# Two-way attention that loads its inputs in both orders, scores a whole group in 512-row products, and reads the slots of all heads in one product

## The chip, the cores and the metric

The kernel runs on one core of a Trainium2 chip. A core has TensorE (PE in the rows), VectorE (DVE), ScalarE (ACT), GpSimd (POOL) and SyncE (SP), which here only issues transfers. The engines run their own programs and meet at semaphores. The metric is the device time of one execution in microseconds (us).

## The reference

```
x: (B, H, S, D) = (8, 8, 512, 64), state: (8, 8, 32, 64)
scores  = x @ state^T / 8;  a  = softmax over the 32 slots; xread = a  @ state
scores2 = state @ x^T / 8;  a2 = softmax over the 512 rows; sread = a2 @ x
rows = concat(xread, sread) by batch, heads side by side: 8 * 544 rows of 512
y = (silu(rms(rows) @ w_gate) * (rms(rows) @ w_val)) @ w_out          # inner width 1536
then an expert layer: rows with y @ w_skip > 0 go to the best of 8 experts, the others stay
```

Every large product is made of a high and a low part of each operand, three products in all.

## The kernel before, in words

The work is in three stages. First comes a **start**: the attention of batch 0 and the splitting of the first twelve weight blocks into high and low parts. Then a loop over `t` = 0 to 8 runs the first dense layer on one batch at a time (`t` = 8 is the 256 slot rows of all batches); between its products stand 20 **slots**, into which each engine puts small steps for the batch after. Last comes the expert layer, which the change does not touch.

One batch's attention is done in two **groups** of four heads. The 64 columns of a pair of heads make 128 rows of a transposed operand. Before the change a group goes through eight segments (`seg` 0 to 7), one to a slot: PE turns the group's states (`sd`, block-diagonal: four heads of 32 slots by 64) and its rows (`xa`) with identity products (L337, L340, L345); makes scores by row, eight products of 64 columns (L353); turns them (L360); turns the scaled exponentials over rows (`e2`, L365) and the normalised exponentials over slots (L371); reads the slots, one head at a time: for each head four products with 32 columns of weights and 64 moving columns (L377); and reads the rows with `sd` (L384). ACT copies out of PSUM and takes exponentials; DVE takes maxima, sums, reciprocals and scales.

In the loop, `up(t, 0, f)` and `up(t, 1, f)` are 12 products each (L420 to L422) into `ps_g` and `ps_v`, and `down(t, f)` is 12 (L438 to L440). For step `f` PE runs `up` 0, slot 2f-3, `up` 1, `down(f-1)`, slot 2f-2. `up(t, 0, f+1)` waits until DVE has multiplied `ps_g` (`gmul`, L914, after ACT's sigmoid L667), and `up(t, 1, f+1)` until it has multiplied `ps_v` (`hmul`, L920). Slots run on ACT and DVE in the same program order as these. Group 0 of the next batch has slots 0 to 7, group 1 slots 8 to 15; squares for the RMS norm come in slot 16 (ACT, L628 and L630), their power on POOL (L1238), the scaling of rows in slot 17 (DVE, L858). DVE's slots also hold the 36 products of the router scores of the batch before (`product`, L937), by the table `LOGITS_IN_SLOT`.

At `t` = 0 the slots also split the remaining weight blocks: SP loads a block into one of three staging buffers (`y`, L1330), ACT rounds it (`weight_high`, L653), DVE takes the rest (`weight_low`, L903). `load_block(b)` waits until block b-3 is done. SP issues all loads and stores in one order: inputs of batch 0, constants, eight blocks, inputs of batch 1, the slot rows' store, and more blocks. At slot 3 of `t` = 0 it issues the router rows (`wrb`, L1338 and L1339).

Slot reads are collected in `sr` (32 rows by 512), squared, scaled and stored in `slot_rows`; for `t` = 8 they are loaded back into `xn`, already scaled.

Of the kernel before, what the change touches and what calls it, by code (L numbers as in the profile page):

```python
# [9 lines left out]
ALU = mybir.AluOpType  # L10
# [7 lines left out]
ATT_PE = ["sd", "x0", "x1", "s", "st", "a2t", "a1t", "srp", "xr0", "xr1"]  # L18
ATT_ACT = ["sd", "x1", "s", "e2", "e1", "a2", "xr0", "xr1"]
ATT_DVE = ["x0", "m2", "n2", "m1", "sub", "eps2", "r2", "a2", "s1", "eps1", "r1", "a1", "a1t", "sr"]  # L20


def build(nc, x, state, w_gate, w_val, w_out, rms_g, w_skip, w_router, w1, w2, router_rows, out):
    B, H, S, DH = x.shape
    NS = state.shape[2]
# [40 lines left out]
    with top:  # L66
# [44 lines left out]
        def bank(name):  # L111
# [15 lines left out]
                 for i in range(2)]  # L127
        ss = sb(mlp, "ss", [P, CH + 1])
# [5 lines left out]
        xa = sb(early, "xa", [P, CH, GW])  # L134
        sd = sb(early, "sd", [P, GW])
        sdt = sb(early, "sdt", [P, NP, P])
        sr = sb(early, "sr", [NS, D])
        xa2 = sb(early, "xa2", [P, CH, GW])
        sd2 = sb(early, "sd2", [P, GW])
        xat2 = sb(early, "xat2", [P, NP, S])  # L140
        sc2 = sb(early, "sc2", [P, S])
        group_inputs = [(xa, sd), (xa2, sd2)]
        group_bufs = [(sdt, xat, soft[:, 0, :], soft[:, 1, :], *stats[0], ps_a, ps_b),
                      (hraw[:, 0:GW].rearrange("p (m k) -> p m k", m=NP), xat2, sc2[:, :], y[:, NW, 0:S],
                       *stats[1], ps_o[0], ps_o[1])]
# [53 lines left out]
        att_ld = [sem(f"att_ld{g}") for g in range(G)]  # L199
# [4 lines left out]
        slot_st = sem("slot_st")  # L204
# [25 lines left out]
        def at_pe(n, step):  # L230
            return n * len(ATT_PE) + ATT_PE.index(step) + 1

        def at_act(n, step):
            return n * len(ATT_ACT) + ATT_ACT.index(step) + 1

# [67 lines left out]
        N_SEG = 8  # L303
# [8 lines left out]
        def slot_part(slot):  # L312
            return slot // N_SEG, slot % N_SEG

# [8 lines left out]
        def pe_program(pe):  # L323
            def att(n, g, seg, together=False):
                xa, sd = group_inputs[g]
                sdt, xat, scf, e2, st_m, st_s, st_2, ps_a, ps_b = group_bufs[g * together]
                sc = scf.rearrange("p (c m) -> p c m", c=CH)
                at_t, a2_t = xat[:, 0, :], xat[:, 1, :].rearrange("p (c m) -> p c m", c=CH)
                if seg == 0:
                    if n and g == 0:  # L330
                        pe.wait_ge(xt_lo, k_at(n - 1, KD - 1))
                    elif g and not together:
                        pe.wait_ge(att_act[0], at_act(n, "xr1"))
                        pe.wait_ge(att_dve[0], at_dve(n, "sr"))
                    pe.wait_ge(att_ld[g], (n + 1) * 2 * HG * 16)
                    for m in range(NP):
                        last = pe.transpose(ps_a[:, m * P:(m + 1) * P], sd[:, m * P:(m + 1) * P], ident[:, :])  # L337
                    last.then_inc(att_pe[g], 1)
                    for c in range(CH):
                        last = pe.transpose(ps_b[:, c * P:(c + 1) * P], xa[:, c, 0:P], ident[:, :])  # L340
                    last.then_inc(att_pe[g], 1)
                elif seg == 1:
                    pe.wait_ge(att_act[g], at_act(n, "sd"))
                    for c in range(CH):
                        last = pe.transpose(ps_a[:, c * P:(c + 1) * P], xa[:, c, P:2 * P], ident[:, :])  # L345
                    last.then_inc(att_pe[g], 1)
                elif seg == 2:
                    pe.wait_ge(att_dve[g], at_dve(n, "x0"))
                    pe.wait_ge(att_act[g], at_act(n, "x1"))
                    W2 = PR * NS  # L350
                    for c in range(CH):
                        for m in range(NP):
                            last = pe.matmul(ps_b[:, c * P + m * W2:c * P + (m + 1) * W2],  # L353
                                             xat[:, m, c * P:(c + 1) * P], sdt[:, m, m * W2:(m + 1) * W2],
                                             start=True, stop=True)
                    last.then_inc(att_pe[g], 1)
                elif seg == 3:
                    pe.wait_ge(att_act[g], at_act(n, "s"))
                    for c in range(CH):
                        last = pe.transpose(ps_a[:, c * P:(c + 1) * P], sc[:, c, :], ident[:, :])  # L360
                    last.then_inc(att_pe[g], 1)
                elif seg == 4:
                    pe.wait_ge(att_dve[g], at_dve(n, "a2"))
                    for c in range(CH):
                        last = pe.transpose(ps_b[:, c * P:(c + 1) * P], e2[:, c * P:(c + 1) * P], ident[:, :])  # L365
                    last.then_inc(att_pe[g], 1)
                elif seg == 5:
# [100 lines left out]
            def front(t):  # L468
                up(t, 0, 0)
                if t == B:  # L470
                    rows_turned(t - 1)
# [1016 lines left out]
```

## Time and profile before

| | us |
|---|---|
| median of three runs (1379.94 to 1383.93) | 1383.88 |
| profiled execution, its own time | 1383.77 |
| span of its trace | 1382.2 |
| PE busy | 1315.8 |
| DVE busy | 708.5 |
| ACT busy | 454.7 |

The own time is the span and 1.6 us around it. PE is busy for 95% of the span. The start takes 62 us until PE runs `up(0, 0, 1)`; each batch of the loop takes 117 us while there is attention in its slots; the change of stage between the loop and the expert layer lies near 1037 to 1074 us.

### The profile page before, as it was taken

To read this page: it belongs to the slowest core of one execution; us is meant where nothing else is said; L and a number is where in the kernel's file an instruction comes from. 1 tells how busy PE (TensorE), PEld (TensorE's weight loads), DVE (VectorE), ACT (ScalarE), POOL (GpSimd) and SP (SyncE) were. 2 spreads that over 40 slices of the span, in tenths; PEclk is the share of its full clock that TensorE was granted. 3 is DMA by queue.
4 is the path that set the end of the run, shared out by engine and by line. 5 is a ranking of instruction groups with operands and counts; after the bars stand their busy time and mean duration, and the time that the engine had idled before them with its cause. 6 is when DMAs were issued, how large, how long until landed. Compare 5 with 4: busy or idle time off the path is not lost.

```text
span 1382.2 us, 20602 instructions
## 1 busy us (share of the span) xinstructions
PE 1315.8 (95%) x6752; PEld 1098.9 (80%) x6753; DVE 708.5 (51%) x1598; ACT 454.7 (33%) x748; POOL 90.3 (7%) x119
## 2 busy tenths in 40 slices
PE   5699999999999999999999999999994999999996
PEld 4587888888888888888888888888993788888885
DVE  4455446646645654564665466465436522543424
ACT  3444332433343233334234324212313411441322
POOL 0000000010010010001001000101010011111111
PEclk8899999999999999999999999999996999999998
DMA  3544421231242133124214221312368622534521
GB/s 79 164 137 137 141 92 49 79 107 46 61 136 67 47 91 123 51 59 145 62 46 121 81 62 46 124 61 64 120 210 286 234 61 68 176 108 143 182 68 27
DMA packets 88295, 143.83 MB, mean 104 GB/s; under 512 B 44863, under 2 KB 44863, under 8 KB 88096
## 3 DMA queue, kind: packets, MB, share of 16 engines
q1 hardware_dynamic: 77920, 118.82, 27.5%
q0 software_dynamic: 6560, 17.23, 3.7%
q10 hardware_dynamic: 3744, 6.84, 1.8%
q8 instruction: 43, 0.70, 0.2%
q14 instruction: 28, 0.23, 0.1%
HBM read 109.91 MB, written 37.28 MB: 106 GB/s over the span
## 4 chain that ended last, share of the span: by engine, by line
PE 84%; DMA 6%; DVE 3%; issue 2%; SPq 2%; ACT 2%; ACTq 1%; DVEq 0%; POOL 0%; POOLq 0%
PE ps_g L420 7%; PE ps_v L420 6%; PE ps_v L422 6%; PE ps_g L422 6%; PE ps_v L421 6%; PE ps_g L421 6%; PE ps_o L438 6%; PE ps_o L440 6%; PE ps_o L439 6%; PE ps_o L565 2%; PE ps_o L567 2%; PE ps_o L566 2%; PE ps_b L377 2%; PE ps_b L353 2%; DMA xres<-sorted_rows 1%
## 5 line engine op out<-in xcount | busy, mean ns | idle before, releaser
L914 DVE TENSOR_TENSOR hraw<-ps_g,hraw 128x512 f32<-128x512 f32 (+1 forms) x108 | 71.5, 662 | 210.8 <-ACT hraw L667 210.8
L420 PE MATMUL ps_g<-weights_sb 128*128 128x512 f32 (+1 forms) x432 | 170.3, 394 | 2.0 <-DVE hraw L914 2.0
L420 PE MATMUL ps_v<-weights_sb 128*128 128x512 f32 (+1 forms) x432 | 171.2, 396 | 0.0
L422 PE MATMUL ps_v<-weights_sb 128*128 128x512 f32 (+1 forms) x432 | 164.6, 381 | 0.0
L422 PE MATMUL ps_g<-weights_sb 128*128 128x512 f32 (+1 forms) x432 | 164.2, 380 | 0.0
L421 PE MATMUL ps_v<-weights_sb 128*128 128x512 f32 (+1 forms) x432 | 163.7, 379 | 0.0
L421 PE MATMUL ps_g<-weights_sb 128*128 128x512 f32 (+1 forms) x432 | 163.6, 379 | 0.0
L674 ACT ACTIVATE h_hi<-hraw 128x512 fp32r<-128x512 f32 (+1 forms) x108 | 65.7, 608 | 293.3 <-DVE hraw L920 293.3
L438 PE MATMUL ps_o<-weights_sb,h_hi 128*128 128x512 f32 x408 | 160.6, 394 | 0.1
L937 DVE SCALAR_TENSOR_TENSOR product<-y,wrb 128x512 f32<-128x512 f32 x252 | 160.1, 683 | 0.0
L440 PE MATMUL ps_o<-weights_sb,h_lo 128*128 128x512 f32 x408 | 159.0, 390 | 0.0
L439 PE MATMUL ps_o<-weights_sb,h_hi 128*128 128x512 f32 x408 | 159.0, 390 | 0.0
L667 ACT ACTIVATE hraw<-ps_g 128x512 f32<-128x512 f32 (+1 forms) x108 | 62.0, 574 | 240.0 <-PE ps_g L422 234.9
L922 DVE TENSOR_TENSOR h_lo<-hraw,h_hi 128x512 fp32r<-128x512 f32 (+1 forms) x108 | 71.6, 663 | 72.9 <-ACT h_hi L674 72.9
L920 DVE TENSOR_TENSOR hraw<-ps_v,hraw 128x512 f32<-128x512 f32 (+1 forms) x108 | 71.0, 658 | 52.9 <-PE ps_v L422 52.6
L420 PEld LDWEIGHTS ps_g<-weights_sb 128*128 128x128 f32 x432 | 81.6, 189 | 17.1 <-DVE hraw L914 2.5
L422 PEld LDWEIGHTS ps_v<-weights_sb 128*128 128x128 f32 x432 | 81.8, 189 | 16.4
L422 PEld LDWEIGHTS ps_g<-weights_sb 128*128 128x128 f32 x432 | 81.5, 189 | 16.2
L420 PEld LDWEIGHTS ps_v<-weights_sb 128*128 128x128 f32 x432 | 81.9, 190 | 14.4 <-DVE hraw L920 1.0
L421 PEld LDWEIGHTS ps_v<-weights_sb 128*128 128x128 f32 x432 | 82.1, 190 | 13.9
L421 PEld LDWEIGHTS ps_g<-weights_sb 128*128 128x128 f32 x432 | 81.7, 189 | 13.5
L440 PEld LDWEIGHTS ps_o<-weights_sb,h_lo 128*128 128x128 f32 x408 | 76.6, 188 | 16.1
(243 smaller groups left out, 2089.8 us busy)
## 6 DMA issues: line engine op xcount, KB each, us to landing
weights_sb<-wo_split SPq DMA_DIRECT2D x96, 512.0 KB, 3.6
raw_sb<-in_moe_w SPq DMA_DIRECT2D x18, 512.0 KB, 5.1
xa<-in_x SPq DMA_DIRECT2D x64, 128.0 KB, 2.1
out<-y SPq DMA_DIRECT2D x8, 1024.0 KB, 6.0
xr<-sorted_rows ACTq DMA_DIRECT2D x26, 257.0 KB, 2.8
sorted_rows<-xres SPq DMA_DIRECT2D x8, 771.0 KB, 7.0
xres<-sorted_rows POOLq DMA_DIRECT2D x24, 257.0 KB, 3.0
wo_split<-weights_sb SPq DMA_DIRECT2D x12, 512.0 KB, 3.3
```

The costliest lines, as they stand in the source:

```text
L420: pe.matmul(ps[:, 0:w], whi, xhi, start=(k == 0), stop=False)
L421: pe.matmul(ps[:, 0:w], whi, xlo, start=False, stop=False)
L422: last = pe.matmul(ps[:, 0:w], wlo, xhi, start=False, stop=(k == KD - 1))
L438: pe.matmul(ps_o[c][:, :], hhi, whi, start=(f == 0), stop=False)
L439: pe.matmul(ps_o[c][:, :], hhi, wlo, start=False, stop=False)
L440: last = pe.matmul(ps_o[c][:, :], hlo, whi, start=False, stop=(f == FC - 1))
L667: act.activation(hraw[:, 0:w], ps_g[:, 0:w], ACT.Sigmoid).then_inc(sig, 1)
L674: act.activation(h_s[0][:, f % 2, 0:w], hraw[:, 0:w], ACT.Copy).then_inc(h_hi_done, 1)
L914: dve.tensor_tensor(hraw[:, 0:w], ps_g[:, 0:w], hraw[:, 0:w], ALU.mult).then_inc(gmul, 1)
L920: dve.tensor_tensor(hraw[:, 0:w], ps_v[:, 0:w], hraw[:, 0:w], ALU.mult).then_inc(hmul, 1)
L922: dve.tensor_tensor(h_s[1][:, f % 2, 0:w], hraw[:, 0:w], h_s[0][:, f % 2, 0:w], ALU.subtract).then_inc(h_lo_done, 1)
L937: dve.scalar_tensor_tensor(out=product[:, n % 2, :], in0=y[:, c, 0:D], scalar=1.0, in1=wrb[:, e, :], op0=ALU.mult, op1=ALU.mult, accum_out ...
```

## The change

The host hands over `x` and `state` in two orders each: `x_rows` (row by row, all heads side by side), `x_cols` (transposed), `state` and `state_cols`. The scores of a group are now made transposed, 128 slots by 512 rows, by two accumulated products with 512 moving rows (`st`); four identity products give the order by row (`nat`). All turns of inputs are gone. The slots of four heads are read by four products of 256 columns (`srp`), whose 32x64 diagonal blocks ACT copies out with the softmax scale (four small copies). Exponentials over rows are no longer scaled on DVE. A group takes six segments, in slots 0 to 6 and 7 to 13, with none in slots 3 and 10.

```diff
-ATT_PE = ["sd", "x0", "x1", "s", "st", "a2t", "a1t", "srp", "xr0", "xr1"]
+ATT_PE = ["st", "nat", "a2t", "a1t", "srp", "xr0", "xr1"]
+ATT_PE_0 = ["st", "nat", "a1t", "xr0", "xr1", "a2t", "srp"]
...
-        SLOT_OF_SQ, SLOT_OF_NORM = 2 * N_SEG, 2 * N_SEG + 1
-        SLOT_OF_PICK, SLOT_OF_RANK = 2 * N_SEG - 1, 2 * N_SEG
-        LOGITS_IN_SLOT = (0, 4, 4, 0, 1, 3, 3, 4, 1, 4, 4, 0, 1, 3, 4)
+        SLOT_OF_SQ, SLOT_OF_NORM = len(SEG_AT), len(SEG_AT) + 1
+        SLOT_OF_PICK, SLOT_OF_EXP, SLOT_OF_RANK = 12, 13, 14
+        LOGITS_IN_SLOT = (3, 2, 2, 4, 3, 4, 4, 3, 2, 2, 4, 3)
...
+                    for m in range(NP):
+                        last = pe.matmul(ps_a[:, :], sdt[:, m, :], xt_in[:, m, :], start=(m == 0), stop=(m == NP - 1))
...
-                    for j in range(HG):
-                        for c in range(CH):
-                            last = pe.matmul(ps_b[0:NS, j * DH:(j + 1) * DH], a2_t[:, c, j * NS:(j + 1) * NS],
-                                             xa[:, c, j * DH:(j + 1) * DH], start=(c == 0), stop=(c == CH - 1))
+                    for c in range(CH):
+                        last = pe.matmul(ps_c[:, 0:GW], a2[:, c * P:(c + 1) * P], xa[:, c, :],
+                                         start=(c == 0), stop=(c == CH - 1))
...
+                    for j in range(HG):
+                        rows = slice(j * NS, (j + 1) * NS)
+                        act.activation(srs[g][rows, :], ps_c[rows, j * DH:(j + 1) * DH], ACT.Copy,
+                                       scale=st_2[rows, 3:4]).then_inc(att_act[g], 1)
...
+                    if k == 0:
+                        pe.wait_ge(att_nrm, c_at(t, c))
...
-            for b in range(2 * KD):
+            for b in range(N_FIRST - KD):
                 load_block(b)
             load_att(1)
-            store_slots(0)
-            for b in range(2 * KD, N_FIRST - KD + 2):
+            for b in range(N_FIRST - KD, N_FIRST - KD + 2):
                 load_block(b)
             for b in range(2 * KD, N_FIRST - KD):
                 store_split(b)
+            store_slots(0)
```

Batch 0 runs in another order: both groups' rows are read before their slots, and the slot reads (`srp`) stand between the first `up` products of `t` = 0. Four weight blocks are split among the attention of batch 0 and eight after it (before: eight and four). The slot rows are stored unscaled; for `t` = 8 they are squared and scaled like the other rows, in slots 14 to 16 of `t` = 7, and SP loads them back at slot 1 of `t` = 7.

PE at the start, before: `ps_a`, `ps_b` hold group 0, `ps_o` group 1.

```order
L337 MATMUL ps_a<-ident,sd 128x128 x2
L340 MATMUL ps_b<-ident,xa 128x128 x4
...
L353 MATMUL ps_b<-sdt,xat 128x64 x8
...
L360 MATMUL ps_a<-ident,soft 128x128 x4
...
L365 MATMUL ps_b<-ident,soft 128x128 x4
...
L371 MATMUL ps_a<-ident,soft 128x128 x4
...
L377 MATMUL ps_b<-xa,xat 32x64 x16
...
L384 MATMUL ps_a<-sd,xat 128x256 x2
```

The same place now, up to the slot read of group 0.

```order
L334 MATMUL ps_a<-xt_in,sdt 128x512 x2
L334 MATMUL ps_o<-xt_in,sdt 128x512 x2
L339 MATMUL ps_b<-ident,soft 128x128 x4
...
L349 MATMUL ps_b<-ident,xat 128x128 x4
...
L365 MATMUL ps_b<-sd,soft 128x256 x2
...
L344 MATMUL ps_o<-ident,soft 128x128 x4
...
L388 MATMUL ps_a<-ident,xn 128x128 x4
...
L355 MATMUL ps_o<-xa,xat 128x256 x4
```

The three input turns and the small products are gone, and the slot read moved from ahead of the row read to behind the turned batch.

ACT in `t` = 0 before, from slot 0 to the sigmoid behind slot 4: L595 copies turned states, L667 is the sigmoid, L674 the rounding of the hidden rows, L602 the copy of scores, L605 and L608 the exponentials.

```order
L595 ACTIVATE sdt<-ps_a 128x256
L653 ACTIVATE weights_sb<-y 128x512 x2
L667 ACTIVATE hraw<-ps_g 128x512
...
L602 ACTIVATE soft<-ps_b 128x512
...
L605 ACT_TABLE_LOAD
L605 ACTIVATE soft,st_t<-ps_a,st_t 128x512
L608 ACTIVATE soft<-soft 128x512
...
L667 ACT_TABLE_LOAD
L667 ACTIVATE hraw<-ps_g 128x512
```

And now, slots 0 and 1: L580 copies the scores, L583 and L587 are the exponentials, L655 the sigmoid.

```order
L580 ACTIVATE soft<-ps_a 128x512
L583 ACT_TABLE_LOAD
L583 ACTIVATE soft,st_t<-ps_a,st_t 128x512
L641 ACTIVATE weights_sb<-y 128x512 x2
L655 ACT_TABLE_LOAD
L655 ACTIVATE hraw<-ps_g 128x512
L587 ACT_TABLE_LOAD
L587 ACTIVATE xat<-xat 128x512
...
L655 ACT_TABLE_LOAD
L655 ACTIVATE hraw<-ps_g 128x512
```

The two exponentials of group 0 stand on both sides of a sigmoid, so that four table loads stand where two stood. In group 1 no sigmoid lies between them.

SP behind the first weight blocks, before and now.

```order
L1330 DMA y<-in_moe_w_val 128x512 x4
L1321 DMA xa<-in_x 128x4x64
L1323 DMA sd<-in_state 32x64
...
L1335 DMA slot_rows<-sr 32x512
L1330 DMA y<-in_moe_w_out 128x512 x4
L1330 DMA y<-in_moe_w_gate 128x512 x2
L1345 DMA wo_split<-weights_sb 128x1024 x4
```

```order
L1325 DMA y<-in_w_out 128x512 x4
L1307 DMA sdt<-in_state_cols 64x32 x4
L1309 DMA xt_in<-in_x_cols 128x2x512
...
L1318 DMA xa<-in_x_rows 128x4x256
L1325 DMA y<-in_w_gate 128x512 x2
L1343 DMA wo_split<-weights_sb 128x1024 x4
L1332 DMA slot_rows<-sr 32x64 x8
```

The inputs of batch 1, now 20 transfers, moved behind four more blocks, and eight small stores stand where one stood.

## Rows read from the trace of the kernel before

**Rows 1.** The page, part 2: tenths of 40 slices of the span.

```profile
PE   5699999999999999999999999999994999999996
PEclk8899999999999999999999999999996999999998
```

**Rows 2.** Busy time by stretch: start, `t` = 0, one later batch, stage change.

```profile
core 0: us, PE busy (x) PEld busy (x) DVE busy (x) ACT busy (x) POOL busy (x), PEclk, DMA share, GB/s
0.00:62.37 62.37, 33.29 (x197) 27.98 (x198) 26.50 (x55) 25.32 (x48) 4.07 (x20) 0.81 0.41 110
62.37:186.00 123.63, 121.77 (x624) 100.71 (x625) 59.00 (x102) 50.94 (x90) 1.53 (x2) 1.00 0.45 145
316.32:433.36 117.04, 117.04 (x610) 97.54 (x610) 67.22 (x170) 40.33 (x67) 5.97 (x6) 1.00 0.28 83
1037.00:1074.00 37.00, 15.42 (x70) 11.83 (x68) 23.91 (x65) 13.57 (x18) 2.54 (x3) 0.66 0.84 291
```

**Rows 3.** Chain of waits: start us, length us; one group's segments, `t` = 1.

```profile
306.97 0.22 PE ps_a L337 x2
307.18 0.44 PE ps_b L340 x4
...
316.32 1.73 PE ps_b L353 x16
318.05 0.28 PE ps_g L420
...
335.96 1.90 PE ps_b L377 x32
337.86 0.43 PE ps_g L420
...
340.81 0.86 PE ps_a L384 x4
```

**Rows 4.** Timeline of the start: start us, length us, engine, line.

```profile
7.27 0.66 PE L337 MATMUL ps_a<-ident,sd 128*128 128x128 f32 x2 [7.27 <-DMA sd<-in_state]
7.73 1.06 PE L340 MATMUL ps_b<-ident,xa 128*128 128x128 f32 x4
...
39.93 0.60 ACT L617 ACTIVATE xn<-ps_o 128x512 f32<-128x512 f32 x1 [0.27 <-PE ps_o L384]
...
46.19 1.05 POOL L1238 TENSOR_TENSOR ss<-ss,minus_half 128x4 f32<-128x4 f32 x1 [42.13 <-DVE ss L854]
...
49.63 1.09 PE L405 MATMUL ps_a<-ident,xn 128*128 128x128 f32 x4 [9.73 <-DVE xn L858]
...
55.15 0.75 DVE L908 SCALAR_TENSOR_TENSOR weights_sb<-ps_b,gain,weights_sb 128x512 fp32r<-128x512 f32 x1
```

**Rows 5.** Timeline, the end of the start.

```profile
59.70 1.28 ACT L667 ACT_TABLE_LOAD   x1
...
60.99 0.60 ACT L667 ACTIVATE hraw<-ps_g 128x512 f32<-128x512 f32 x1
61.62 0.69 DVE L914 TENSOR_TENSOR hraw<-ps_g,hraw 128x512 f32<-128x512 f32 x1 [1.22 <-ACT hraw L667]
```

**Rows 6.** Transfers issued up to 90 us: count, size, median us to landing.

```profile
y<-in_moe_w_gate SPq DMA_DIRECT2D x9, 256.0 KB, 3.0
```

**Rows 7.** Who waited for whom, 62.4 to 190 us: total, times, longest.

```profile
ACT weights_sb L653 <- DMA y<-in_moe_w_out: 7.5, 1, 7.5
PE ps_a L384 <- DVE sr L849: 1.1, 1, 1.1
```

**Rows 8.** Timeline of SP and ACT in `t` = 0.

```profile
91.53 0.43 SPq L1339 DMA_DIRECT2D wrb<-in_router_rows  x1
...
102.94 0.63 ACT L653 ACTIVATE weights_sb<-y 128x512 fp32r<-128x512 f32 x1 [7.48 <-DMA y<-in_moe_w_out]
```

**Rows 9.** Groups by line and shape, batch at 316 to 433 us.

```profile
L937 DVE SCALAR_TENSOR_TENSOR product<-y,wrb 128x512 f32<-128x512 f32 x37 | 23.6, 683 | 0.0
L667 ACT ACT_TABLE_LOAD x3 | 3.8, 1283 | 0.1
```

More of the change, by code:

```diff
@@ L197, in build @@
         logit_done = sem("logit_done")
[L199 removed]
+        att_ldt = [sem(f"att_ldt{g}") for g in range(G)]
+        att_ldx = [sem(f"att_ldx{g}") for g in range(G)]
         att_pe = [sem(f"att_pe{g}") for g in range(G)]
@@ L338, in att @@
                     last.then_inc(att_pe[g], 1)
+                elif seg == "nat":
+                    pe.wait_ge(att_act[g], at_act(n, "sc"))
                     for c in range(CH):
-                        last = pe.transpose(ps_b[:, c * P:(c + 1) * P], xa[:, c, 0:P], ident[:, :])
+                        last = pe.transpose(ps_b[:, c * P:(c + 1) * P], sc[:, c, :], ident[:, :])
                     last.then_inc(att_pe[g], 1)
-                elif seg == 1:
-                    pe.wait_ge(att_act[g], at_act(n, "sd"))
-                    for c in range(CH):
[L345 to L367, printed above, removed]
-                    pe.wait_ge(att_dve[g], at_dve(n, "a1"))
@@ L435, in down @@
                     pe.wait_ge(y_cp, c_at(t - 1, CH - 1))
+                elif f == 0:
+                    for g in range(G):
+                        pe.wait_ge(att_act[g], at_act(0, "sr3"))
                 for c in range(chunks_of(t)):
@@ L477, in pe_program @@
             pe.wait_ge(pool_set, N_SET)
-            for seg in range(N_SEG):
+            for seg in ("st", "nat", "a1t", "xr", "a2t"):
                 for g in range(G):
@@ L604, in att @@
+                ps_c = ps_o[2 + g] if together else ps_a
+                if seg == "st":
+                    act.wait_ge(att_pe[g], at_pe(n, "st"))
+                    act.activation(scf, ps_a[:, :], ACT.Copy).then_inc(att_act[g], 1)
+                elif seg == "e2":
                     act.wait_ge(att_dve[g], at_dve(n, "n2"))
-                    act.activation(e2[:, :], ps_a[:, :], ACT.Exp, bias=st_2[:, 1:2], scale=SCALE,
+                    act.activation(e2, ps_a[:, :], ACT.Exp, bias=st_2[:, 1:2], scale=SCALE,
@@ L690, in front @@
                 gate(t, 0)
+                if t == 0:
+                    for g in range(G):
+                        att(0, g, "srp", together=True)
                 hidden(t, 0)
                 gate(t, 1)
-            for seg in range(N_SEG):
+            for seg in ("st", "e2", "nat"):
                 for g in range(G):
                     att(0, g, seg, together=True)
-                if seg >= 3:
-                    weight_high(seg - 3)
+                if seg != "st":
+                    weight_high(0 if seg == "e2" else 1)
+            weight_high(2)
+            for g in range(G):
+                att(0, g, "xr", together=True)
             squares(0)
-            weight_high(5)
-            weight_high(6)
-            weight_high(7)
+            for g in range(G):
+                att(0, g, "a2t", together=True)
+            weight_high(3)
             act.wait_ge(const_ld, 3 * 16)
@@ L705, in act_program @@
                 split_in(0, k)
-            for b in range(2 * KD, 2 * KD + FB):
+            for b in range(KD, N_FIRST - KD):
                 weight_high(b)
@@ L1079, in dve_program @@
                 split_in(0, k)
-            for b in range(2 * KD, 2 * KD + FB):
+            for b in range(KD, N_FIRST - KD):
                 weight_low(b)
@@ L1261, in pool_program @@
             roots(0)
-            for t in range(B - 1):
+            for t in range(B):
                 roots(t + 1)
```

309 lines of the change are left out of this document (160 added, 149 removed).

## The prediction

> **What bounds the kernel now.** I read the slices first: PE is busy at nine tenths or more almost everywhere, at the full granted clock, except in the first two slices and in one at three quarters of the span [rows 1]. Then the busy time by stretch [rows 2]: the start has 33.3 us of PE in 62.4; t = 0 has 121.8 in 123.6, so it stands still for only 1.9 us; a later batch has 117.0 in 117.0, while DVE has 67 and ACT 40. The stage change (1037 to 1074 us) is transfers and follows the loop's end. So in the loop each microsecond of PE work removed is a microsecond gained, as long as DVE, ACT and the loads stay hidden; in the start it is the chain through all engines; behind the loop nothing changes but its date. The sum is made against the profiled execution's own time, 1383.8 us (span 1382.2 and 1.6 around it), which is the median of the runs too.
>
> **PE work of one group in the loop.** Before [rows 3]: turning the states 0.22; turns of four blocks 0.44 each, five of them (L340, L345, L360, L365, L371) 2.20; scores L353 1.73; slot read L377 1.90; row read L384 0.86 for each PSUM bank, 1.73. Sum 7.78 us.
> The row x4 for two products shows that each fp32 product is two instructions; 0.86/4 = 0.215 us for 256 moving columns is 0.84 ns a column. The same row prices the new forms. st: two products, four instructions of 512 columns, 4 x 0.43 = 1.72. srp: four products of 256 columns, eight instructions, 8 x 0.215 = 1.72. nat, a2t and a1t: 3 x 0.44 = 1.32. xr as before, 1.73. Sum 6.49, so 1.29 less. The small score products before paid 1.73/16 = 0.108 us for 64 columns, twice the rate by columns, so that the new form, which streams twice the columns in all, costs the same. The gain is in the turns (1.10 us: three of inputs, the states' among them, by 0.22 and 2 x 0.44) and in the slot read (0.18).
> One more piece: the first product behind the slot read takes 0.43 us where one elsewhere takes 0.23, and behind the scores 0.28 [rows 3]. The slot read is the one segment with 32 columns of weights; with 128 I expect the usual 0.23, another 0.20 gone (bounds 0 and 0.25). Each group saves 1.49 us. Batches 1 to 7 are done in the loop, 14 groups: **-20.9 us** (bounds -18.1 and -21.6). A batch falls from 117.04 to about 114.1 us.
>
> **What must stay hidden in a batch.** DVE loses a copy of 0.61, a scaling of about 0.4 and a small copy in each group, about 2.7 us a batch. ACT loses two copies and gains four small ones a group, about even, and gains two table loads of 1.28 us [rows 9] in group 0, because the sigmoid lies between its two exponentials. I follow the tightest place, from the moment T at which slot 0 begins. PE: st to 1.7, up to 4.5, nat, up and down to 10.4, a2t, up to 13.6, up and down to 19.1, a1t, up to 22.3. ACT and DVE: copy 2.35, maximum and sign 3.15, exponential 4.5, table and sigmoid 6.4, gate product 7.1, maximum and difference 8.4, second exponential 9.0 (its table load fits before), two router products (0.62 each by the pace of [rows 9]'s line, 0.68 long) 9.6, hidden product 10.3, low part 11.6, sums and scaling 13.8, two more router products 15.0, gate 15.7, four router products 18.2, hidden product 18.9. Every PE wait comes later than its release; the smallest gap is at up(t, 1, 4), 22.3 and a slot read of 1.7 against 18.9, and at up(t, 0, 3), 10.8 against 7.1. So I cost the added tables at nothing, with 3.4 us of cover; beyond that each microsecond counts seven times. The inputs of the batch after (20 issues of about 0.5 us, by the 0.43 of [rows 8] and some 0.08 between two; 10 us) now start at slot 13 and stand ahead of the load of down block 11. That block is needed some 32 us after slot 13 and would land after about 18. The store of the slot rows, eight issues or 4 us, is followed by a load not needed until the next batch. Both cost nothing.
> Here the Trainium skill speaks against the change: "ScalarE: Activation LUTs", section "Rules for kernel authors", asks to do all functions of one table set before switching, and its section "What ACT_TABLE_LOAD costs" puts a switch at 1.28 us and a drain of 1.38. The row agrees with the 1.28 [rows 9]; the sigmoid of 60.99 begins 1.29 us after the load's start at 59.70 [rows 5], so this trace shows no drain behind a load. By the page's figure the four drains of the chain above would make it 5.5 us later, an estimate from that page, PE would wait 2.1 us a batch, and the sum would end near 1373; rival C has the mechanism, priced by rows.
>
> **The start.** Before: the last rows of batch 0 are copied to xn at 40.53, PE turns them from 49.63, the last split ends at 55.90 [rows 4], the gate product at 62.31 [rows 5], and up(0, 0, 1) starts at 62.37.
> After, to the copy of xn: five issues of 0.5 us from 1.66 and a landing of 3.0 [rows 6] give st at 7.1 (before 7.27). PE starts slow: four turns took 0.85 us there (chain pace of the 1.06 us row at 7.73, rows 4) and take 0.44 later. So two st of 3.4 each end at 14.0. Copy, maximum and sign of group 1: 15.4. DVE then waits for block 0, whose load now stands behind 23 issues (13.3 + 3.0, ACT 0.6): done at 17.8. Maxima and differences of two groups 2.6: 20.4; exponential, block 1: 22.3; sums and scaling of two groups 3.8: 26.1; block 2 and the copy of group 0: 27.3. PE reads the rows of two groups, slow at first: 5.6, to 32.9, and ACT's copy to 33.6: 6.9 us earlier than before. Then four squares 3.0, mean 0.2, one power of 1.05 instead of two (the row's 1.05 and a second of about 0.5), and turning that begins behind the first scaled chunk: the first turn is complete at 40.0, before 50.7. Splitting takes 5.2 as before: 45.2, that is 10.7 earlier.
> Given back: now eight blocks follow instead of four. Three wait in their buffers (done at 45.9, 46.5, 47.2); each of the others is loaded when the one three before it is done, 2.9 us and 1.3 for ACT and DVE: 50.3 to 51.5 for blocks 7 to 9, 10 and 11 by 55.1. Table load, sigmoid and product (1.28, 0.6, 0.7): 57.1 against 62.3, **-5.2 us**. The slot reads of batch 0 lie in PE's wait for block 7 and behind up(0, 1, 0), to 54.7, and cost nothing if PE has its full clock by then; at the lower of its levels (1.2 instead of 2.4 GHz, as in the start's rows) they and up end at 59, which takes 2 back. Bounds -9 and -1.5.
>
> **t = 0.** SP has to issue the inputs of batch 1 from 54.7 to 65, then blocks 12 and 13 (landed 68.6), four stores, eight small stores to 71.5, and blocks 14 and 15 (landed 75). Slots 0 and 1 stand at 65.6 and 70.0 on PE, and PE needs these splits only by hmul of f = 2, at 79.0 against a release at 78.3. The router rows (2.4 MB) hold up the next down block: before, their issue at 91.5 and ACT's end of waiting at 102.94, 7.5 us [rows 7, 8], cost PE 1.1 [rows 7]. After, they are issued near 86.3, and the block lands near 97.7. ACT then rounds it, waits for DVE, rounds the hidden rows and only then copies the rows of group 0 out: 101.5. PE, faster now, comes to slot 7 at 99.3 and waits for that copy (att_act of group 0): 2.2 us. Against 1.86 before [rows 2]: **+0.4 us**, bounds -1.9 (no wait) and +8 (each of the three places late by two or three).
>
> **Sum.** 1383.8 - 20.9 - 5.2 + 0.4 = 1358.1 us. The three terms' bounds added would give 1351 to 1372.
>
> **Rivals.**
> A, the loop's small gain is partly spent on waits at t = 0 and in slots 0 to 3 of each batch. For it: 0.7 us of cover at t = 0, and the longer ACT chain. Against: 3.4 us of cover later, DVE at 57% [rows 2]. A wait of 1 us a batch and 6 more at t = 0 give 1371.
> B, it doesn't do what it says on PE: a 512-column instruction costs more than twice a 256-column one, or the saved turns come back as gaps between segments. For it: no 512-column fp32 product is in this trace. Against: time goes by columns for 256 [rows 3]. With 1.49 us lost again in each of 14 groups only the start remains: 1379.
> C, slower: the added table loads come onto PE's path. Place: the chain from st's copy to the hidden product of f = 3, in every batch. Its price by rows, if nothing in it overlaps: four loads behind their waits instead of beside them, 4 x 1.28 = 5.1, and the seven router products of slots 0 to 2 ahead of DVE's steps instead of beside ACT's, 7 x 0.62 = 4.3 [rows 9]. That is 9.4 late with 3.4 of cover: PE waits 6.0 us in each of seven batches, 42 us: 1400. It beats the gain once the chain is 7.1 us late. Against: the sigmoid's load at 59.70 starts straight behind the work before it [rows 5], and DVE's order has attention ahead of the router products.
> D, more than forecast: st warm from the first group, blocks landing faster, no wait in t = 0: 1350.
>
> **How the numbers follow.** Forecast (1351 to 1366) 0.73; A 0.15; B 0.05; C 0.03; D 0.04. The range runs from 1350 to 1371: below lies half of D, above half of A, B and C, some 0.17 together. A difference of 0.3%, 4 us, is about what a measurement of this kernel can tell from none. Faster by more than that: forecast, A, D and most of B, 0.95; within it 0.02; slower 0.03.
>
> **What would show it.** In the profile after, a batch of the loop should take 114.1 us with PE idle near zero; 115.5 or more with waits on gate or hidden products speaks for A or C, and without them for B. st should read 1.7 us for four instructions, srp 1.7, and the first product behind srp 0.23. up(0, 0, 1) should start near 57, its predecessor being ACT and DVE on block 11. In t = 0 a wait of about 2 us should stand before the st of group 1 in slot 7, on ACT's copy of xn. A stage change that is not 37 us long, or an expert layer of other length than before, would make the sum wrong in a part that I took as fixed.

## The result and the profile after

The median fell from 1383.5 to **1359.4 us** (1357.0 to 1361.5), a ratio of 0.983 with a 95% interval of 0.981 to 0.986. The profiled execution took 1358.8 us of its own time (span 1356.6): 24.9 less than before, where the sum had said 25.7. The total is right; three of its parts are not, as dates on PE in both traces show. A date of a segment is the end of the product ahead of it, and the last row holds what the own time has around the span.

| stretch on PE | before | after | gained | forecast |
|---|---|---|---|---|
| to `up(0, 0, 1)` | 62.37 | 59.43 | 2.9 | 5.2 |
| from there to slot 0 of `t` = 1 | 127.55 | 125.84 | 1.7 | 2.6 |
| six batches, `t` = 1 to 6 | 702.24 | 682.38 | 19.9 | 17.9 |
| `t` = 7 and 8, to PE's last product of the loop | 145.1 | 146.6 | -1.5 | 0 |
| behind the loop | 346.5 | 344.6 | 1.9 | 0 |

(The forecast of 20.9 for seven batches is 2.98 each, one of them in `t` = 0, where 0.4 was taken off.)

The slices of the page look as in [rows 1]; busy time by stretch answers to [rows 2]. The rows are the start, `t` = 0 up to 175.61, one batch, and the stage change.

```profile
PE   3799999999999999999999999999993999999996
PEclk7799999999999999999999999999896999999998
```

```profile
0.00:59.43 59.43, 29.75 (x104) 21.11 (x106) 23.87 (x49) 23.35 (x45) 3.53 (x19) 0.80 0.31 92
59.43:175.61 116.18, 114.16 (x507) 92.73 (x508) 52.97 (x91) 53.83 (x98) 1.38 (x1) 0.99 0.57 188
185.27:299.00 113.73, 113.73 (x518) 93.14 (x517) 63.74 (x161) 42.40 (x71) 5.93 (x5) 1.00 0.27 85
1012.00:1049.00 37.00, 16.72 (x75) 12.71 (x74) 23.28 (x64) 12.60 (x16) 2.53 (x3) 0.68 0.84 292
```

A batch takes 113.73 us and PE is busy in all of it; the stage change is about as long as before (from PE's last product of the loop to its first one of an expert 23.0 us, before 23.3). The chain of waits for one group, against [rows 3] (start, length):

```profile
299.00 1.72 PE ps_a L334 x4
303.49 0.44 PE ps_b L339 x4
309.42 0.44 PE ps_a L344 x4
318.08 0.44 PE ps_b L349 x4
321.30 1.73 PE ps_a L355 x8
328.52 0.86 PE ps_b L365 x4
329.38 0.86 PE ps_a L365 x4
```

Each form costs what its columns said, 1.72 for `st` and 1.73 for the slot read. A product behind any of these segments is 0.23 us. Adding up segments and the longer products behind two of them before (0.43 and 0.28), a batch should fall by 2 x 1.54 = 3.08; it fell by 3.31. The last 0.23 stands in no segment: it is spread over the 432 instructions of `up` and `down` in a batch, about half a nanosecond on each.

The start, on a timeline (start, length, engine, line), against [rows 4, 5]:

```profile
8.25 3.66 PE L334 MATMUL ps_a<-xt_in,sdt 128*128 128x512 f32 x4 [8.25 <-DMA xt_in<-in_x_cols]
...
34.65 0.60 ACT L605 ACTIVATE xn<-ps_o 128x512 f32<-128x512 f32 x1 [0.27 <-PE ps_o L365]
...
38.26 1.05 POOL L1227 TENSOR_TENSOR ss<-ss,minus_half 128x4 f32<-128x4 f32 x1 [34.19 <-DVE ss L839]
...
56.12 0.63 ACT L641 ACTIVATE weights_sb<-y 128x512 fp32r<-128x512 f32 x1 [1.39 <-DMA y<-in_w_out]
56.76 1.28 ACT L655 ACT_TABLE_LOAD   x1
58.06 0.60 ACT L655 ACTIVATE hraw<-ps_g 128x512 f32<-128x512 f32 x1
58.55 2.60 ACT L598 ACTIVATE sr<-ps_o,st_t 32x64 f32<-32x64 f32 x8
58.69 0.69 DVE L901 TENSOR_TENSOR hraw<-ps_g,hraw 128x512 f32<-128x512 f32 x1 [1.22 <-ACT hraw L655]
59.43 0.79 PE L403 MATMUL ps_g<-weights_sb 128*128 128x512 f32 x1 [3.32 <-DVE hraw L901]
60.02 0.63 PE L404 MATMUL ps_g<-weights_sb 128*128 128x512 f32 x1
60.45 0.63 PE L405 MATMUL ps_g<-weights_sb 128*128 128x512 f32 x1
```

The steps are the forecast ones, each later than said: `st` at 8.25 (7.1), the last copy to xn done at 35.25 (33.6), block 11 split at 57.5 (55.1). PE has waited 3.32 us when `up(0, 0, 1)` begins, and the products that follow start 0.43 apart instead of 0.23: the granted clock from 59.43 to 62.80 is 0.51, the lower of the two levels.

SP's queue in `t` = 0 (start, length, issues; what came between two rows stands under them):

```profile
56.20 2.39 SPq L1307 DMA_DIRECT2D sdt<-in_state_cols  x4
...
67.15 1.16 SPq L1325 DMA_DIRECT2D y<-in_w_gate  x2
68.36 3.42 SPq L1343 DMA_DIRECT2D wo_split<-weights_sb  x4
71.82 5.57 SPq L1332 DMA_DIRECT2D slot_rows<-sr  x8
77.43 1.22 SPq L1325 DMA_DIRECT2D y<-in_w_gate  x2
...
90.15 0.43 SPq L1337 DMA_DIRECT2D wrb<-in_router_rows  x1
91.45 0.33 SPq L1325 DMA_DIRECT2D y<-in_w_out  x1
```

And where PE meets it, in slot 7 of `t` = 0:

```profile
101.97 0.63 ACT L641 ACTIVATE weights_sb<-y 128x512 fp32r<-128x512 f32 x1 [6.09 <-DMA y<-in_w_out]
...
105.11 0.59 ACT L605 ACTIVATE xn<-ps_a 128x512 f32<-128x512 f32 x1
...
105.75 1.98 PE L334 MATMUL ps_a<-xt_in,sdt 128*128 128x512 f32 x4 [1.63 <-ACT xn L605]
```

The wait named in the forecast is there, on the copy named, 1.6 us for 2.2. But it ends at 105.75 and not at 101.5: the whole of `t` = 0 runs four microseconds behind. One more wait, of 0.4 us, stands ahead of it, on the hidden product that needs block 14 (L907, released at 83.4).

### The profile page after: what moved, and what is told of

It reads as the page before. It is cut to its first block, busy times and chain, and to the rows that moved or that the text cites. A ratio compares the mean times of both kernels' runs of the same rounds, so it can differ in the third digit from the quotient of the medians.

```text
span 1356.6 us, 19195 instructions
## 1 busy us (share of the span) xinstructions
PE 1290.4 (95%) x6016; PEld 1062.8 (78%) x6017; DVE 682.8 (50%) x1539; ACT 470.4 (35%) x782; POOL 86.5 (6%) x112
## 4 chain that ended last, share of the span: by engine, by line
PE 85%; DMA 6%; DVE 2%; SPq 2%; issue 2%; ACT 1%; ACTq 1%; DVEq 0%; POOL 0%; POOLq 0%
PE ps_g L403 7%; PE ps_v L403 7%; PE ps_v L405 7%; PE ps_g L405 7%; PE ps_v L404 7%; PE ps_o L426 6%; PE ps_g L404 6%; PE ps_o L425 6%; PE ps_o L424 6%; PE ps_o L550 3%; PE ps_o L552 3%; PE ps_o L551 3%; PE ps_a L334 2%; PE ps_a L355 2%; PE ps_g L528 1%
## 5 line engine op out<-in xcount | busy, mean ns | idle before, releaser
L403 PE MATMUL ps_g<-weights_sb 128*128 128x512 f32 (+1 forms) x432 | 174.4, 404 | 3.3 <-DVE hraw L901 3.3
L405 PE MATMUL ps_g<-weights_sb 128*128 128x512 f32 (+1 forms) x432 | 165.6, 383 | 0.0
L404 PE MATMUL ps_g<-weights_sb 128*128 128x512 f32 (+1 forms) x432 | 165.0, 382 | 0.0
L655 ACT ACTIVATE hraw<-ps_g 128x512 f32<-128x512 f32 (+1 forms) x108 | 61.9, 573 | 207.8 <-PE ps_g L405 207.6
L907 DVE TENSOR_TENSOR hraw<-ps_v,hraw 128x512 f32<-128x512 f32 (+1 forms) x108 | 71.2, 659 | 83.7 <-PE ps_v L405 83.5
L403 PEld LDWEIGHTS ps_g<-weights_sb 128*128 128x128 f32 x432 | 82.9, 192 | 19.6 <-DVE hraw L901 3.7
L404 PEld LDWEIGHTS ps_g<-weights_sb 128*128 128x128 f32 x432 | 83.0, 192 | 16.3 <-issue 1.7
L405 PEld LDWEIGHTS ps_g<-weights_sb 128*128 128x128 f32 x432 | 82.6, 191 | 16.3
```

What stands on the lines that cost most here:

```text
L403: pe.matmul(ps[:, 0:w], whi, xhi, start=(k == 0), stop=False)
L404: pe.matmul(ps[:, 0:w], whi, xlo, start=False, stop=False)
L405: last = pe.matmul(ps[:, 0:w], wlo, xhi, start=False, stop=(k == KD - 1))
L655: act.activation(hraw[:, 0:w], ps_g[:, 0:w], ACT.Sigmoid).then_inc(sig, 1)
L907: dve.tensor_tensor(hraw[:, 0:w], ps_v[:, 0:w], hraw[:, 0:w], ALU.mult).then_inc(hmul, 1)
```

## The experiments

**Theory.** The loop is bound by PE's own work, so that any cut of it counts in full and nothing else counts below some 3.4 us of cover (the time by which a release comes ahead of PE's need). `t` = 0 is bound by SP's one queue (inputs of batch 1, eight small stores, blocks, router rows), so that a gain in the start is given back ahead of slot 7. **Rivals:** the added table loads are on PE's path; batch 0's new order is what gained; the time of `t` = 0 is set by ACT and DVE. All runs are the changed kernel with one edit, the last two with several. Unless a median stands with it, a number is read from its trace; the changed kernel's own dates are slot 0 of `t` = 0 at 69.51, slot 7 at 105.75, slot 0 of `t` = 1 at 185.27. How far single traces differ is shown by the five that share the changed kernel's start (its own, both exponentials together, router rows later, four and ten exponentials): `up(0, 0, 1)` stands at 59.43 to 61.58. Three of them share all of `t` = 0 as well (its own, four and ten exponentials): `up(0, 0, 1)` at 59.43, 59.87 and 60.71, slot 0 of `t` = 1 at 185.27, 185.78 and 185.61. The start's differences are mostly gone by then, as the theory says.

**Batch 0 in the loop's order.**

```diff
-ATT_PE_0 = ["st", "nat", "a1t", "xr0", "xr1", "a2t", "srp"]
+ATT_PE_0 = ATT_PE
...
-            for seg in ("st", "nat", "a1t", "xr", "a2t"):
+            for seg in ("st", "nat", "a2t", "a1t", "srp", "xr"):
```

> The changed kernel with batch 0 in the order of the loop: both slot reads ahead of the row reads, none between the first up products. Theory: the order takes both slot reads (3.4 us at the lower clock and some 2.3) off the chain to the squares of batch 0, so that with the old order the last copy to xn ends near 39.4 instead of 35.25 and up(0, 0, 1) starts near 63.5 instead of 59.4; total about 4 us more, 1363. Rival: the blocks split behind the turned batch bound the start in any order; then up(0, 0, 1) stays near 59.5 and the total near 1359.

Median 1359.9 us, the same; 1363 was expected. `up(0, 0, 1)` came at 61.09 (63.5 expected), 1.7 later than in the changed kernel's trace, and slot 0 at 71.21; slot 7 stood at 105.35 and slot 0 of `t` = 1 at 184.85, both earlier than with the new order. Its waits, 54 to 186 us, show that PE's wait ahead of slot 7 had shrunk from 1.6 to 0.2 us, and the one of 0.4 is gone:

```profile
PE ps_g L403 <- DVE hraw L893: 3.5, 1, 3.5
PE ps_v L403 <- DVE weights_sb L882: 1.7, 1, 1.7
PE ps_a L334 <- ACT xn L601: 0.2, 1, 0.2
```

So the new order is worth nothing in the total. Whether it gains in the start is open: 61.09 lies within the 59.43 to 61.58 of the traces with the new order.

**Slot reads by narrow weights.** The 32 weight columns of each head, its output in its own 32 partitions; before, all heads wrote to the first 32.

```diff
-                    for c in range(CH):
-                        last = pe.matmul(ps_c[:, 0:GW], a2[:, c * P:(c + 1) * P], xa[:, c, :],
-                                         start=(c == 0), stop=(c == CH - 1))
+                    for j in range(HG):
+                        for c in range(CH):
+                            last = pe.matmul(ps_c[j * NS:(j + 1) * NS, j * DH:(j + 1) * DH],
+                                             a2[:, c * P + j * NS:c * P + (j + 1) * NS],
+                                             xa[:, c, j * DH:(j + 1) * DH], start=(c == 0), stop=(c == CH - 1))
```

> The changed kernel with the slot read head by head again: 16 products with 32 columns of weights and 64 moving columns, each to its 32 partitions, instead of 4 of 256 columns. All else stays. Theory: the read takes 1.90 us instead of 1.73 and the product behind it 0.43 instead of 0.23, 0.37 a group, so a batch of the loop takes 114.47 instead of 113.73 and the total is 5.2 us more, 1364.5. Rival: the gap behind the read came from what stood in that slot, not from the narrow weights; then the product behind takes 0.23, a batch 114.07, the total 2.4 more.

Median 1359.2, where 1364.5 was expected. The chain:

```profile
323.77 1.32 PE ps_a L356 x32
325.09 0.43 PE ps_v L405
325.52 0.23 PE ps_v L406
```

The 0.43 behind narrow weights is back, so the step that gave it to them is shown. The read itself takes 1.32 us for 32 instructions, where the same count took 1.90 in [rows 3]: 41 ns each against 59. In the read's own code what differs is where the output lies; no run changed that alone in the kernel before. With the gap the pair costs 0.40 us a batch less than the changed kernel's, 113.33. `t` = 0 lost 2.9 for it: the second read of batch 0 ended later, SP's inputs for batch 1 wait for it (58.71 instead of 56.20), block 14 went out at 79.88, and PE waited 4.4 us for the hidden product behind it; for 4.8 us after that the granted clock was 0.50 and eleven products took 0.43. Slot 7 stood at 109.05.

**Both exponentials behind one table load.** The attention's steps of group 0 stand behind the sigmoid in the `nat` slot.

```diff
-                    att(t + 1, *SEG_AT[s])
-                    if SEG_AT[s][1] == "st":
+                    if SEG_AT[s][1] == "nat":
...
+                    att(t + 1, *SEG_AT[s])
```

> The changed kernel with ACT's exponential over the rows moved from the st slot to the nat slot of its group in the loop, so that no sigmoid lies between the two and two table loads a batch fall away. Theory: the loads are hidden, a batch stays at 113.7 us and the total within 1 us of 1359. Rival (the grouping rule): the two loads, 2.57 us a batch, lie on PE's path; then a batch falls towards 111.2 and the total by up to 18. In between: waits at t = 0 alone change, by 1 or 2 us.

Median 1358.3; the batch 113.73 us to the hundredth. The added loads cost nothing.

**Four and ten further exponentials on ACT** in slot 0 of `t` = 1 to 6, added work that nothing uses.

```diff
+                    if t and s == 0:
+                        for i in range(10):
+                            act.activation(xat[:, 1, :], soft[:, 0, :], ACT.Exp, scale=SCALE).then_inc(extra, 1)
+                            act.wait_ge(extra, (t - 1) * 10 + i + 1)
```

> The changed kernel with four more exponentials of 128x512 (0.65 us each, 2.6 in all) on ACT in slot 0 of t = 1 to 6, behind the first exponential of group 0. Theory: that place has 3.4 us of cover (hidden product of f = 2 done at 195.5 in the trace, needed at 198.9), so a batch stays at 113.73 us and the total at 1359. Rival: the added table loads have eaten the cover; then each of six batches takes up to 2.6 more, 16 in all.

> The same with ten more exponentials, 6.5 us. Theory: 3.4 us are covered and 3.1 show as PE's wait on the gate or hidden products of f = 2 in each of six batches: batch 116.9 instead of 113.7, total 19 more, 1378. Rival: the cover is larger (the DVE and ACT steps behind catch up) and the batch grows by less than 1.5; or there is none and it grows by 6.5, 39 in all.

Four (2.6 us) left the batch at 113.72, median 1357.0. Ten (6.5 us) gave 1384.7 (1378 expected), a ratio of 1.002 to the kernel before (1.001 to 1.004): the whole gain gone. Waits of PE, 180 to 900 us:

```profile
PE ps_g L404 <- DVE hraw L906: 16.6, 6, 2.8
```

6.5 less 2.8 makes 3.7 us of cover. The wait begins 10.9 us behind slot 0, at `up(t, 0, 3)`, for which the prediction had 10.8 against 7.1, also 3.7; the smallest gap named there, 3.4, is at another product. Batches took 117.17 and 118.38 by turns, 3.4 and 4.7 more. All six have the wait of 2.8. In the longer ones some eight products at 0.43 stand behind it; in the shorter ones the products keep 0.23, and `up(t, 1, 3)` loses another 0.4 us on the hidden product (202.39).

**Work in PE's wait of the start:** twelve products into a free bank.

```diff
+                    for _ in range(12):
+                        pe.matmul(ps_o[0][:, :], wg_s[0][:, 0, 0:P], xt_s[0][:, 0, :], start=True, stop=True)
```

> The changed kernel with 12 products into a free bank behind the slot read of group 1 in t = 0, where PE waits 3.3 us for the first gate product. Theory: that wait lets the clock fall, and the next 8 products take 0.43 us instead of 0.23; with PE kept busy the 12 products of up(0, 0, 1) take 2.8 us instead of 4.4 and the total is 1.6 us less, 1357. Rival: the lower clock there has nothing to do with the wait; then the products after 59.4 keep 0.43 and nothing is won.

Median 1359.0, where 1357 was expected. `up(0, 0, 1)` at 59.52, its products now at 0.23 and the granted clock 1.00; slot 0 at 67.98, 1.5 earlier. Of that 0.7 was left at slot 0 of `t` = 1 (184.57), since 2.3 us of waiting for the hidden product had taken its place.

**Eight blocks among the attention of batch 0, four behind** (as in the kernel before).

```diff
-            weight_high(2)
+            for b in range(2, 5):
+                weight_high(b)
...
-            weight_high(3)
+            for b in range(5, 2 * KD):
+                weight_high(b)
```

> The changed kernel with eight weight blocks split among the attention of batch 0 and four behind the turned batch, as before the change (it has four and eight). Theory: block 11 is done some 4 us earlier, so that up(0, 0, 1) starts at 56.2, straight behind the slot read of group 1, and PE keeps its full clock: slot 0 of t = 0 at 65 instead of 69.5. But up to slot 7 t = 0 goes at the pace of SP's issues, which start with the inputs of batch 1 at 56.2 in any case: slot 7 stays at 105 to 106 and the total within 1 us of 1359. Rival: PE's own chain sets t = 0; then all 4.5 us come through, slot 7 at 101.3, total 1354.5.

Median 1358.4. `up(0, 0, 1)` at 55.69, 3.7 earlier, at full clock. PE's waits from 54 to 186 us, and SP's block 14:

```profile
PE ps_v L403 <- DVE hraw L909: 3.7, 1, 3.7
PE ps_g L403 <- DVE hraw L903: 1.6, 1, 1.6
```

```profile
77.19 1.22 SPq L1330 DMA_DIRECT2D y<-in_w_gate  x2
```

Block 14 goes out where it did before (77.43), and slot 7 stands at 106.47. Slot 0 had been at 64.22, 5.3 us earlier. All of it is given back: PE waited 5.3 us, and behind the wait of 3.7 the granted clock was 0.50 to 88.5, where eleven products at 0.43 cost some 2 us more.

**The router rows at slot 13 instead of 3.**

```diff
-                    if s == 3:
+                    if s == 13:
```

> The changed kernel with the router rows (2.4 MB) issued at slot 13 of t = 0 instead of slot 3. Theory: the down block behind them lands 3 us after its issue instead of 10.5, ACT copies the rows of group 0 in time, and PE's wait of 1.6 us before the st of slot 7 goes: slot 7 at 104.1 or a little earlier, total 1.6 to 2 us less. Rival: the blocks themselves are late by SP's queue, and slot 7 stays at 105.

Median 1358.7. From slot 0 at 71.67 to slot 7 PE took 34.01 us, the pace of the loop, against 36.24. The date of slot 7, 105.68, proves nothing by itself, as this execution's start was 2 us late (SP's inputs at 57.98). ACT's copy does:

```profile
102.95 0.60 ACT L605 ACTIVATE xn<-ps_a 128x512 f32<-128x512 f32 x1 [0.27 <-PE ps_a L365]
```

It ended at 103.55 instead of 105.70, and it waited for PE, not PE for it. The wait is gone, and the router rows were its cause. With the late start, slot 0 of `t` = 1 at 184.93 shows little of it, and the 1.6 to 2 us expected of the total are not seen.

**SP's queue in another order.** The columns of batch 1 go out as soon as `st` of batch 0 has read the old ones, the rows last.

```diff
-            for b in range(N_FIRST - KD):
-                load_block(b)
-            load_att(1)
-            for b in range(N_FIRST - KD, N_FIRST - KD + 2):
+            for b in range(N_FIRST - KD + 2):
...
+                if b == KD - 1:
+                    load_cols(1)
...
+            load_rows(1)
```

> The change with SP's loads of batch 1 in another order: the columns (xt, the 512-column inputs) are issued behind block 3 and wait for the transposed scores (st) of batch 0 alone, the rows (in natural order) behind the w_out and first slot stores, in place of both standing ahead of blocks 12 and 13 and waiting for the slot reads of both groups (56.2 us in the trace of the change). Theory (SP's row of waits and issues sets the pace of t=0): block 14 is issued at 66 to 72 us instead of 77.4, the start of the blocks stays at about 59.4 us, the wait of 1.6 us ahead of slot 7 is gone or under 0.5, slot 7 starts at about 103.5 instead of 105.75, slot 0 of t=1 at about 183 instead of 185.3, and the whole takes about 2 us less than the change (1357). Rival (the pace of t=0 is ScalarE's or VectorE's, not SP's): block 14 comes earlier, slot 7 stays at 105 to 106, and the whole stays at 1359.

Median 1355.8, ratio 0.981 (0.979 to 0.983). Blocks 12 and 13 went out at 55.15 and block 14 at 72.64, 4.8 us earlier; ACT finds it landed, where it had waited 0.7 us, and PE's wait of 0.4 is gone. From slot 0 at 71.35 PE took 33.91 us to slot 7 and did not wait there either, but only because this start was late by 1.8 us. The router rows still held ACT's copy:

```profile
104.50 0.59 ACT L605 ACTIVATE xn<-ps_a 128x512 f32<-128x512 f32 x1
```

It ended at 105.09, 0.6 earlier than in the changed kernel, and PE's `st` began 0.05 behind it. Slot 0 of `t` = 1 stood at 184.66, also 0.6 earlier; two microseconds were expected.

The same copy ended between 104.8 and 106.2 in eight of the nine traces that have the router rows at slot 3 (107.57 in the run with narrow slot reads), whatever was done ahead of it. In seven of them `st` of slot 7 began within 0.06 us behind it.

**All three edits together** (SP's order, blocks early, router late).

> The same order of SP's loads, and with it both edits that were tried alone: eight of the first sixteen blocks are split inside the attention of batch 0 and four behind it (alone: first block product at 55.7 us, all given back ahead of slot 7), and the router's rows stand at slot 13 (alone: no wait at slot 7). Theory (each was given back to SP's pace alone): the first block product starts at about 56, slot 0 of t=0 at 65 to 66, slot 7 at 99.5 to 100, slot 0 of t=1 at about 179, six us earlier than in the change, and the whole takes 1352 to 1353. Rival (one more wait, of VectorE's low halves or of ScalarE's high halves, holds slot 7 where it is): slot 7 at 104 to 106 and the whole at 1358 to 1359.

Median **1348.4** (1352 to 1353 expected), ratio 0.977 (0.974 to 0.979). Start, `t` = 0 and `t` = 1 by stretch:

```profile
0.00:63.65 63.65, 37.42 (x141) 27.76 (x143) 26.82 (x54) 26.49 (x53) 3.53 (x19) 0.84 0.52 162
63.65:176.94 113.29, 113.29 (x513) 92.70 (x513) 53.29 (x91) 52.25 (x92) 1.39 (x1) 1.00 0.48 158
176.94:290.67 113.73, 113.73 (x517) 93.16 (x517) 63.74 (x161) 42.41 (x71) 5.93 (x5) 1.00 0.28 85
```

```profile
64.47 5.24 SPq L1338 DMA_DIRECT2D y<-in_w_gate  x2
```

Block 14 goes out 13 us earlier, the copy of group 0's rows ends at 95.51, and PE is busy in all of `t` = 0. `up(0, 0, 1)` stands at 55.12, slot 7 at 97.65, slot 0 of `t` = 1 at 176.94, 8.3 earlier: 5.9 ahead of slot 0, 2.2 of waits up to slot 7, 0.2 behind. Each edit alone moved that date by -0.6 to +0.5. PE meets SP's row of issues at two places, at the hidden product behind block 14 (83.4 in the changed kernel) and at the copy behind the router rows (105.7). SP's order took away the first, the router edit the second, and the earlier start alone ran into the first. No run has two of the three edits, so the share of each is argued from these dates. In the traces the loop ends 11.4 us earlier, 8.3 here and 3.0 at `t` = 8, which is not the edits' doing as far as is known (below); the medians differ by 11.0, and by 9 when each is set against the kernel before that ran beside it.

**The same with the narrow slot reads.**

> The same again, with the slot read as 16 products of 32 weight columns, each head's to its own 32 partitions (alone: 1.32 us for a read instead of 1.90, 0.40 us a batch). Theory: the loop's batch takes 113.33 us instead of 113.73 in each of six batches and t=0 nearly as much, so that the whole takes about 2.8 us less than the run without this part, 1349.5 to 1350.5. Rival (the read's end decides when SP may load the rows of the next batch, as it did in the run with this part alone, where t=0 lost 2.9 us): the loop gains its 2.4 us, t=0 loses 1 to 3, and the whole stays level with the run without this part.

Median **1345.9**, ratio 0.974 (0.972 to 0.976): 36.2 us below the kernel before, beside which it ran, where the change alone gains 24. `t` = 0 and `t` = 1:

```profile
63.70:176.58 112.88, 112.88 (x561) 91.96 (x561) 53.28 (x91) 52.26 (x92) 1.38 (x1) 1.00 0.49 158
176.58:289.91 113.33, 113.33 (x565) 92.40 (x565) 63.73 (x161) 42.40 (x71) 5.93 (x5) 1.00 0.28 86
```

## Why the prediction was right, and where it was not

**The loop: right in its mechanism.** Every row of a group came as priced, and the 0.20 behind the slot read was settled by the run that brought narrow weights back. The term was sized too small: 3.31 a batch measured, 2.98 forecast, and 3.08 by the term's own outer bound. Of the 0.33, 0.10 is the product behind the scores, 0.28 in [rows 3], which the prediction quoted and did not count; 0.23 is spread over the products of `up` and `down`, and why is open. Rival B falls with the rows of `st` and the 0.23 behind each segment.

**What must stay hidden: right.** From `t` = 1 to 7 PE waits for nothing on ACT or DVE, which also answers rival A. The cover at `up(t, 0, 3)` was measured at the 3.7 us that the prediction's two dates give. Taking the two added loads away changed nothing, and 2.6 us more on ACT changed nothing; with 6.5 us more, rival C's mechanism appeared in the chain named and ate the whole gain. Here the Trainium skill, "ScalarE: Activation LUTs", section "What ACT_TABLE_LOAD costs", would put a drain of 1.38 us beside each load of 1.28. The rows again show the function 1.30 us behind the load's start (56.76 and 58.06), and with the four drains of the prediction's estimate from that page, 5.5 us against a cover of 3.7, PE would have waited in every batch, so that the measurement decides against it here.

**The start: mis-sized, -5.2 against -2.9.** Three steps failed. First the inputs, whose five issues ended at 4.78 instead of 4.16 (0.6 each, not 0.5) and whose landing came 3.5 us behind them instead of the 3.0 of a block's row, as the transfer of 512 KB takes longer than the block of 256 (1.15 late at `st`). Then 0.5 more by the copy to xn, and 0.7 more in the eight blocks behind the turned batch. That is the difference of 2.3. From issue to landing, where [rows 6] have 3.0:

```profile
xt_in<-in_x_cols SPq DMA_DIRECT2D x16, 512.0 KB, 3.9
```

This trace has the earliest start of the five that share it; with the latest, at 61.58, the gain would read 0.8.

The clock's part was named and put at 2 us, as falling on the slot reads; it fell on the products behind the 3.3 us wait instead and so is booked under `t` = 0: the first twelve took 4.6 us there and 3.0 in the run with work in the wait. And the order of batch 0, which the sum treated as a gain of the start, is worth nothing in the total, and nothing that the traces can tell in the start.

**`t` = 0: the wait was right, the pace was wrong.** Forecast were slot 0 at 65.6, slot 7 at 101.5 and a wait of 2.2; measured 69.51, 105.75 and 1.6. The failed step is SP's row: it was said to have its eight slot stores out by 71.5. They take 0.7 us each, not 0.5, the four block stores ahead of them 0.86 each, and the inputs wait for the second slot read of batch 0 (56.20, where 54.7 was said); block 14 went out at 77.43. That the router rows then hold the next block, and so PE, was right and shown by moving them. The forecast also read each of these places as a cost of its own. The runs showed that they are one row: work in PE's wait gained 1.5 us ahead of slot 0 and the blocks 5.3, of which SP's pace took back 0.8 and all, until the queue was mended as well. With that, the rival "ACT and DVE set the pace of `t` = 0" falls too: ACT's 52 and DVE's 53 us of work are the same in the run where PE never waits.

**Behind `t` = 6: taken as fixed, and not fixed.** -1.5 at `t` = 8 and +1.9 behind the loop nearly cancel. The first is one step of the clock (below). The second is within what traces differ by: from PE's last product of the loop to the end of the span the thirteen traces, all with the same expert layer, took 340.7 to 345.0 us. What differs there was not tried.

So the total came within 0.8 us of the profiled execution (1.3 of the median) by errors of opposite sign: start 2.3 and `t` = 0 0.9 too good, loop 2.0 and the rest 0.4 too poor. That they cancel so closely is luck.

## What to carry to other kernels

Where one engine is busy in all of a stage, price a change there segment by segment, with the instruction behind each segment, and it will hold to a few tenths. Where stages hand over, draw up the row of one queue's issues with its waits before crediting any gain ahead of it: a gain counts only if every releaser of the next wait moves with it, so test edits together, not only one by one. A run without a wait shows that the wait's cause is gone only if the releaser came earlier, and not if the waiting engine came later. And measure cover by adding work until it breaks.

## What the runs showed of the hardware

**Narrow weights.** Instructions with 32 columns of weights and 64 moving ones took 59 ns each when all wrote to the same 32 partitions (kernel before) and 41 when each head wrote to its own (changed kernel with narrow slot reads); that the output's place is the cause is argued, not shown. Either way the next product, with 128 columns of weights, took 0.43 instead of 0.23.

**The clock after a wait of some three microseconds.** Behind PE's wait of 3.32 us came products at 0.43 up to 62.8, at a granted clock of 0.51; with the wait filled by products that nothing uses they took 0.23, at 1.00. In the run with ten exponentials six waits of 2.8 us stand in the loop. Behind three of them, in every second batch, the clock fell too, as at 316.42 (chain; the granted clock from 317.8 to 321.3 is 0.51):

```profile
316.42 0.50 PE ps_g L404
...
318.15 0.43 PE ps_g L404
318.58 0.43 PE ps_g L405
```

Behind the other three (199.24, 434.79, 670.33) the products took 0.23, and so they did behind waits of 1.6 us (changed kernel), 2.3 (work in PE's wait) and 2.7 (both exponentials together) in the start and in `t` = 0. Behind the waits of 3.7 and 4.4 in `t` = 0 (blocks early, narrow slot reads) the granted clock was 0.50 up to 88.5 and 91.5, and eleven products took 0.43.

**The clock at `t` = 8 comes in steps.** From slot 0 of `t` = 1 to PE's last product of the loop the changed kernel took 829.0 us; the ten other traces of kernels with the same loop took 829.0, 827.5 or 825.9 (those with narrow slot reads corrected by 0.40 a batch). The difference is in two stretches of `t` = 8, here of the changed kernel and of the run with all three edits (start and end, PE busy, granted clock, DMA):

```profile
951.00:965.00 14.00, 14.00 (x97) 0.84 0.43 151
965.00:979.00 14.00, 13.65 (x89) 0.91 0.24 75
```

```profile
940.00:954.00 14.00, 14.00 (x106) 1.00 0.44 150
954.00:968.00 14.00, 13.65 (x98) 1.00 0.25 76
```

PE is as busy in both, and more instructions fit at the higher clock. In the changed kernel the granted clock is 0.50 from 960.58 to 967.41, in the run with work in PE's wait (827.5) from 960.44 to 963.86, and in the one with all three edits (825.9) it stays at 1.00. The kernel before had one such step: 847.4 less six times 3.31 is 827.5. In the changed kernel the clock falls while the last of 48 small instructions run (turns of 128 columns and router products of 9); which execution gets a step is open. A difference of 1.5 or 3 us between single profiles of these kernels therefore says nothing by itself, and dates ahead of `t` = 8 are what compares them.
